# Loading the first head's k and q as eight transfers on two queues instead of two broadcasts

## The diff under test

The two broadcast transfers (each 128 partitions x 768 columns, read twice from one 64 x 768 source) become eight transfers of 64 partitions x 384 columns. SyncE issues the four of k, and ScalarE the four of q ahead of its other work. The broadcast of proj becomes two transfers, between the halves of k. There is a semaphore for each column half, which counts to 32 for its two transfers, and VectorE and ScalarE wait for each half where they waited once.

```diff
-        first_k_loaded = semaphore("first_k_loaded")
-        first_q_loaded = semaphore("first_q_loaded")
+        first_k_loaded = [semaphore(f"first_k_loaded_{half}") for half in range(2)]
+        first_q_loaded = [semaphore(f"first_q_loaded_{half}") for half in range(2)]
...
         def sync_program(e):
-            def twice(src):
-                return src.partition_broadcast(2)
-
...
-            e.dma_start(first_raw[:, 1, :], twice(kT[0])).then_inc(first_k_loaded, 16)
-            e.dma_start(first_raw[:, 0, :], twice(qT[0])).then_inc(first_q_loaded, 16)
-            e.dma_start(proj_raw[:], twice(proj)).then_inc(proj_loaded, 16)
+
+            for half in range(2):
+                for rows in (TOP, BOTTOM):
+                    e.dma_start(first_raw[rows, 1, columns(half)], kT[0][:, columns(half)]).then_inc(first_k_loaded[half], 16)
+                if half == 0:
+                    for rows in (TOP, BOTTOM):
+                        e.dma_start(proj_raw[rows, :], proj).then_inc(proj_loaded, 16)
             e.dma_start(flips[:], flip).then_inc(flips_loaded, 16)
...
         # VectorE, first_operands
-                    if half == 0:
-                        e.wait_ge(first_k_loaded, 16)
+                    e.wait_ge(first_k_loaded[half], 32)
                     e.tensor_scalar(km_ops[:, 0, cols], raw_k, SCALE, None, ALU.mult).then_inc(first_k_high, 1)
...
-                        e.wait_ge(proj_loaded, 16)
+                        e.wait_ge(proj_loaded, 32)
...
         # ScalarE
+            for half in range(2):
+                for rows in (TOP, BOTTOM):
+                    e.dma_start(first_raw[rows, 0, columns(half)], qT[0][:, columns(half)]).then_inc(first_q_loaded[half], 16)
             for stage, key in ORDER:
                 if stage == "first_operands":
...
-                    if half == 0:
-                        e.wait_ge(first_k_loaded, 16)
+                    e.wait_ge(first_k_loaded[half], 32)
                     e.activation(k_ops[BOTTOM, 0, cols], raw_k[BOTTOM], ACT.Copy, scale=SCALE).then_inc(first_k_bottom, 1)
-                    if half == 0:
-                        e.wait_ge(first_q_loaded, 16)
+                    e.wait_ge(first_q_loaded[half], 32)
                     e.activation(q_ops[:, 0, cols], raw_q, ACT.Copy).then_inc(first_q_high, 1)
```

## The computation

```python
q_bits = (q @ proj > 0); k_bits = (k @ proj > 0)          # proj is 64 x 6
mask = bucket(q_bits)[:, :, :, None] == bucket(k_bits)[:, :, None, :]
scores = where(mask, (q @ k.T) / sqrt(64), -1e9)
attn = softmax(scores) @ v
x = attn with the heads side by side                       # 1536 x 512
x = sum over e of p[:, e] * (relu(x @ w1[e]) @ w2[e])      # 4 experts, 512 x 1024 x 512
h = x @ w_in                                               # 512 x 2048
out = where(h >= 1, h, where(h <= -1, 0, (h + 1)**2 / 4)) @ w_out
```

## The kernel as it stood

| | before |
|---|---|
| time, median of 3 | 1065.04 us |
| profiled execution: time / span | 1064.21 / 1062.4 us |
| TensorE matmuls, busy | 1021.9 us (96%) |
| VectorE, busy | 493.2 us (46%) |
| ScalarE, busy | 391.6 us (37%) |
| GpSimd, busy | 463.1 us (44%) |
| TensorE's granted clock, mean | 0.999 |

### Its profile

One profiled execution on the slowest core, in us unless ns is written; L12 is line 12 of the kernel. 1 busy time (PEld: TensorE's weight loads), 2 busy tenths in 40 slices (PEclk: granted clock), 3 DMA queues, 4 the chain that ended last, 5 costly groups with the idle time before them and its releaser, 6 DMA issues.

```text
span 1062.4 us, 12990 instructions
## 1 busy us (share of the span) xinstructions
PE 1021.9 (96%) x4976; PEld 862.6 (81%) x4976; DVE 493.2 (46%) x789; ACT 391.6 (37%) x726; POOL 463.1 (44%) x437
## 2 busy tenths in 40 slices
PE   1899999999999999999999999999999999999998
PEld 0688888888988888888888888888888888888887
DVE  2899999999422222222222222222275334243342
ACT  1688888888320311202022030210225315052240
POOL 0578888886110153351523516234115417054250
PEclk9999999999999999999999999999999999999999
DMA  2844444440230001111011110111101201101002
GB/s 59 223 121 128 127 110 115 120 115 13 99 130 10 27 13 40 40 40 40 0 40 40 40 40 2 38 40 41 40 2 39 80 1 40 40 1 40 1 21 99
DMA packets 27859, 59.94 MB, mean 56 GB/s; under 512 B 3734, under 2 KB 5910, under 8 KB 27670
## 3 DMA queue, kind: packets, MB, share of 16 engines
q1 hardware_dynamic: 27798, 59.11, 18.8%
HBM read 38.24 MB, written 3.17 MB: 39 GB/s over the span
## 4 chain that ended last, share of the span: by engine, by line
PE 76%; DVE 17%; DMA 3%; issue 1%; ACT 1%; POOL 1%; SPq 0%; ACTq 0%
PE psum L442 74%; DVE row_negmax L650 6%; DVE probsT_lo L663 6%; DMA probs<-in_qT 2%; DVE qm_ops L639 1%; DVE attn_raw L672 1%; DVE row_inverse L581 1%; DMA k_ops<-kq_raw 1%; PE psum L511 1%; DMA kq_raw<-in_qT 1%; DVE row_weight L658 1%; ACT probs L786 0%; POOL kq_raw L863 0%; PE psum L498 0%; DVE row_inverse L583 0%
## 5 line engine op out<-in xcount | busy, mean ns | idle before, releaser
L442 PE MATMUL psum<-x_hi,w_hi 128*128 128x512 f32 (+1 forms) x592 | 227.1, 384 | 0.0
L442 PE MATMUL psum<-x_hi,w_lo 128*128 128x512 f32 (+1 forms) x592 | 226.9, 383 | 0.0
L442 PE MATMUL psum<-x_lo,w_hi 128*128 128x512 f32 (+1 forms) x592 | 226.9, 383 | 0.0
L845 POOL TENSOR_TENSOR w_lo<-w_raw,w_hi 128x512 fp32r<-128x512 f32 x96 | 123.1, 1288 | 221.7 <-ACT w_hi L755 221.7
L825 ACT ACTIVATE h_hi<-psum 128x512 fp32r<-128x512 f32 (+1 forms) x92 | 54.2, 589 | 390.6 <-PE psum L442 390.6
L688 DVE SCALAR_TENSOR_TENSOR h_lo<-psum,h_hi 128x512 fp32r<-128x512 f32 (+1 forms) x92 | 62.6, 680 | 187.5 <-ACT h_hi L825 187.5
L442 PE MATMUL psum<-h_hi,w_hi 128*128 128x512 f32 x384 | 149.4, 389 | 0.0
L442 PE MATMUL psum<-h_lo,w_hi 128*128 128x512 f32 x384 | 149.4, 389 | 0.0
L442 PE MATMUL psum<-h_hi,w_lo 128*128 128x512 f32 x384 | 149.4, 389 | 0.0
L908 POOL TENSOR_TENSOR acc<-acc,tmp 128x512 f32<-128x512 f32 x72 | 93.2, 1294 | 119.2 <-DVE tmp L708 119.2
L442 PEld LDWEIGHTS psum<-x_hi,w_hi 128*128 128x128 f32 x592 | 111.2, 188 | 21.8
(11 more groups left out here) (75 smaller groups left out, 1483.1 us busy)
## 6 DMA issues: line engine op xcount, KB each, us to landing
w_raw<-in_w SPq DMA_DIRECT2D x16, 1024.0 KB, 5.1
w_raw<-in_w_in SPq DMA_DIRECT2D x4, 1024.0 KB, 5.0
w_raw<-in_w_out SPq DMA_DIRECT2D x4, 1024.0 KB, 5.2
v_raw<-in_v SPq DMA_DIRECT2D x16, 192.0 KB, 2.5
gate<-gate_dram SPq DMA_DIRECT2D x1, 3072.0 KB, 9.5
out<-acc SPq DMA_DIRECT2D x12, 256.0 KB, 2.0
kq_raw<-in_kT SPq DMA_DIRECT2D x15, 192.0 KB, 3.1
kq_raw<-in_qT SPq DMA_DIRECT2D x15, 192.0 KB, 3.4
```

The costliest lines, as they stand in the source:

```text
L442: made = e.matmul(psum[:, bank, 0:width], left, right, start=t == 0 and n == 0, stop=t == MT - 1 and n == 2)
L845: e.tensor_tensor(w_lo[:, u % 2, t, :], w_raw[:, u % 2, t, :], w_hi[:, u % 2, t, :].bitcast(F32), ALU.subtract).then_inc(w_low_done, 1)
```

## Expected

The prediction took TensorE, busy 96% of the span, to set the end, its first matmul delayed by the broadcast of q. GpSimd's subtraction ending near 10.0 instead of 24.16 takes off 14.2 us: 1065.0 - 14 = 1051 us, range 1047 to 1055.

## Measured

The kernel now needs 1.2% less time.

The changed kernel takes 1051.36 us (median of four, 1051.13 to 1053.1), against 1065.02 us before (median of four): the medians differ by 13.7 us. The ratio of the two kernels' times is put at 0.9882, with a 95% interval of 0.9868 to 0.9896, which comes to 11.1 to 14.1 us less. The forecast was 1051.

What follows compares the result with a forecast made beforehand.

Steps and rivals of the forecast that it cites:

- What a late start costs: TensorE, busy 96% of the span, sets the end; any delay of its first matmul, at 21.92 us, is paid in full.
- The slow rate is the broadcast's: DMA from 6 to 16 us: mostly 49 GB/s comes from the broadcast's shape, two copies drawn through few engines.
- The landing times: First k and q loads: last k half issued by about 4.3 us, landing near 7; q's near 6.
- GpSimd's subtraction: First head, after ScalarE's copies end near 8.2 us: 1.76 us long, ending near 10.0 where it ended at 24.16.
- Head 1's loads: Head-1 loads and flips, issued behind 15.5 us before, move up to about 6 us and hold nobody.
- The sum of 14.2 us: Start of the kernel: time taken off by GpSimd's subtraction ending near 10.0 us instead of 24.16.
- Everything behind "should shift whole": All work after the start runs in the same program order and shifts whole: 1065.0 - 14 = 1051.
- The strongest rival: Program's first transfers are slow, not the broadcast; last halves land near 20 us, 1066 us; chance of slower 0.02.

## Looking back

### Why the prediction was right

**The cause.** The 13.7 us (1065.02 to 1051.36) come from the form of the two transfers, and nothing else in the change brought a gain that the runs can tell from zero. A source of 2 x 64 rows of 768 gets the work of about two of the 16 DMA engines; a source of 64 or 128 plain rows gets that of 11 to 15. A view of engine use by stretch (start and end, length, busy time and instructions of PE, PEld, DVE, ACT and POOL, granted clock, DMA share, GB/s) shows it. Before:

```profile
6.00:16.00 10.00, 0.00 (x0) 0.00 (x0) 0.91 (x2) 0.52 (x1) 0.00 (x0) 1.00 0.13 52
```

After:

```profile
2.00:4.00 2.00, 0.00 (x0) 0.00 (x0) 0.00 (x0) 0.49 (x1) 0.00 (x0) 1.00 0.73 212
4.00:6.00 2.00, 0.00 (x0) 0.00 (x0) 1.15 (x4) 1.96 (x4) 0.00 (x0) 1.00 0.67 183
```

The share is a mean over the 16 engines; the profile does not show each. A share of 0.13 is as much as 2.1 engines that are always busy, at 52 GB/s; 0.73 and 0.67 are as much as 11 to 12, at about 200 GB/s. Four runs place it. With the plain transfers alone, whole and on one queue, the kernel took 1052.24 us (0.9891 of the kernel before, with an interval of 0.9876 to 0.9905 that overlaps the change's own, 0.9868 to 0.9896). With the halves and the two queues but a broadcast for each half it took 1063.74, as before the change. With one transfer of 2 x 64 rows of two heads that lie apart, so that no address was read twice, it took 1063.78. With one transfer of 128 rows of two heads that adjoin it took 1048.18, at a share of 0.92 and 336 GB/s from 2 to 4 us. So neither the second reading, nor the size of a transfer, nor the single queue, nor the start of the program was slow. Nor was it the broadcast of proj: it was gone in the run with broadcast halves, which gained nothing, and still there in the run with 128 rows.

The Trainium skill says so too: on its page "DMA: Bandwidth & Descriptors", section "Rules for kernel authors", an outermost dimension of size c below 16, such as a leading broadcast of c copies, "confines the whole DMA to at most c engines". The share of 0.13 (2 of 16 would be 0.125) and the run with the heads apart agree with it. The same section of the Trainium skill advises against two transfers to disjoint halves of the partitions where one to all 128 would do. The runs agree in direction: 1048.18 us with one transfer each for k and q, 1052.24 with two, though in the first of these proj had one transfer fewer as well. What that shows is fewer issues; that two such transfers wait for each other, which is the Trainium skill's reason, no run here tests. A broadcast as one transfer has no such form here, since its source begins with a dimension of 2; two plain transfers are the way around it that was measured.

**What a late start costs.** The prediction said that TensorE is busy 96% of the span, so that whatever delays its first matmul is paid in full. What is paid is a late start of the scores. With broadcast halves the first matmul came 5.85 us sooner (21.92 to 16.07) and the first scores 0.79, and the kernel was no faster (1063.74 us). With the change the first matmul moved by 14.79 us (21.92 to 7.13), the first scores by 14.17 (27.06 to 12.89) and the median by 13.66.

**The slow rate is the broadcast's.** The prediction read the low rate as the broadcast's shape, two copies drawn through few engines, with the issues behind it held up. Right, except that copies are not needed for it: two different heads that lie apart were as slow. With broadcast halves the issue of the flips, a transfer of 0.5 KB, again took 6.67 us; with plain transfers it took 0.58. The 18.79 us that the prediction read as one transfer, that of q, hold that of k as well, which went ahead of it at the same low rate.

**The landing times.** The last half of k was put near 7 us and q's near 6. ScalarE used them at 6.47 and, behind its other copies, at 7.02 us. GpSimd's subtraction, which the last projections wait for, was to end near 10.0 us and ended at 8.82: it began 0.6 us sooner than forecast and took 1.20 us instead of 1.76. In the other runs with fast transfers it took 0.99 to 1.89 us; what sets this was not tried.

**Head 1's loads.** The prediction said that the next head's loads would move up to about 6 us and hold nobody. They moved up, to 5.65 us for its q, but the rest of this step was wrong. VectorE's program has the scaling of head 1 ahead of the first head's mask bits; in the changed kernel VectorE idles 1.08 us for head 1's q and scales it at 9.04 us, and that chain starts the scores at 12.89 us. By GpSimd's end alone the start would have moved by 15.34 us (24.16 to 8.82); it moved by 14.17. With three needless issues added ahead of head 1's loads, VectorE's first step on the scores came 1.91 us later and the kernel took 1053.49 us. With one transfer of 128 rows each for k and q, and so four issues ahead of head 1's loads instead of seven, VectorE did not wait for them, and the scores moved by 15.29 us (27.06 to 11.77). The sum of 14.2 us came out by luck: GpSimd's end was put too late by 1.2 us and this wait was left out, two errors of about one size against each other.

**Everything behind "should shift whole".** Nearly. The first scores are 14.17 us ahead, the first expert product 13.13 us (266.57 to 253.44), which is the whole difference of the two spans. The scaling of head 1 and the issue of head 2's k load, before:

```profile
22.68 0.61 DVE L627 TENSOR_SCALAR kq_raw<-kq_raw,kq_scale 128x768 f32<-128x768 f32 x1
...
29.64 0.49 SPq L396 DMA_DIRECT2D kq_raw<-in_kT  x1
```

After, with the scaling of head 2 behind them:

```profile
9.04 0.62 DVE L627 TENSOR_SCALAR kq_raw<-kq_raw,kq_scale 128x768 f32<-128x768 f32 x1 [1.08 <-DMA kq_raw<-in_qT]
...
16.02 0.49 SPq L397 DMA_DIRECT2D kq_raw<-in_kT  x1
...
20.39 0.92 POOL L860 TENSOR_SCALAR kq_raw<-kq_raw,kq_scale 128x768 f32<-128x768 f32 x1 [11.56 <-DMA kq_raw<-in_qT]
```

The first half microsecond is the wait for head 1 again: its scaling is 13.64 us ahead (22.68 to 9.04), and the issue of head 2's k load, which waits until head 1's parts have been moved, 13.62 (29.64 to 16.02). With the transfers of 128 rows, where VectorE did not wait for head 1, that issue was 15.30 us ahead, as the scores were (15.29). The second half microsecond is head 2's q load: it was scaled 3.84 us after its issue (16.55 to 20.39) instead of 3.36 (30.17 to 33.53), so that the issue of head 3's q load is 13.10 us ahead (41.54 to 28.44). Why that load took longer was not tried.

**The strongest rival**, that the first transfers of a program are slow whatever their shape, fell: in the changed kernel the first ones land in medians of 2.7 and 3.0 us.

### What to carry to other kernels

Where a load ahead of all work shows a small DMA share (0.13 here) and its source begins with a small dimension (2 here), write it as plain transfers by rows, or as one whose source has its rows in front; a second queue and smaller pieces of the same shape brought nothing here. Look at what stands behind a slow transfer as well: issues and plain loads on the same queue were held up with it. Do not count on an earlier first matmul: find the stage that later work hangs on, here the first scores. Once the slow transfer is gone, look at the issues ahead of the next load that is needed: three more of them made the scores 1.91 us later. Whether fewer issues pay was not settled: with three fewer the kernel took 1049.67 us, and with larger transfers of 128 rows 1048.18, and both intervals overlap that of the change.

### What the runs showed of the hardware

With two queues that each carry transfers with a source of 2 x 64 rows, the stretch from 4 to 6 us shows:

```profile
4.00:6.00 2.00, 0.00 (x0) 0.00 (x0) 0.00 (x0) 0.00 (x0) 0.00 (x0) 1.00 0.13 50
```

That is a share of 0.13 and 50 GB/s for the two together, as one queue had alone (0.13 and 52), so the second queue added no engines' work. Plain loads issued behind them from 10.25 to 13.1 us raised the rate to between 111 and 268 GB/s from 11.5 to 14 us, and then it fell back to 49. An estimate from those slices is that some 380 of their 480 KB were moved then; yet the last of head 1's loads, 192 KB issued at 11.03 us, landed at 22.03 us, against 3.37 us for the same load behind plain transfers. This fits a few engines that the slow transfers hold while the others run free, but the profile does not show each engine. An issue behind the slow transfers took longer itself: 6.67 us instead of 0.58 for a transfer of 0.5 KB. That a full queue is the reason was read from this and not tried.
